# Two per-row scalars move to ScalarE, weight pieces to VectorE, and the first loads to another queue, in a fused attention and feed-forward kernel

## The chip, the cores and the metric

The kernel runs on one core of one Trainium2 chip. The metric is the device time of one execution in microseconds. A core has TensorE (PE in the profile), VectorE (DVE), ScalarE (ACT), GpSimd (POOL) and SyncE (SP). They share an on-chip memory and 16 DMA engines, and run their own instruction streams, tied together by semaphores only. DMAs are issued by SyncE or, after the change, also by ScalarE.

## What is computed

```python
scores = scale * np.matmul(q, k.transpose(0, 1, 3, 2))      # 4 batches, 8 heads, 576 x 64
kth = np.partition(scores, -32, axis=-1)[..., -32:-31]
scores = np.where(scores >= kth, scores, -1000000000.0)
scores = scores - np.max(scores, axis=-1, keepdims=True)
attn = np.exp(scores)
attn = attn / (np.sum(attn, axis=-1, keepdims=True) + 1e-09)
x = np.matmul(attn, v)                                      # -> 2304 tokens x 512
h = x @ w_in                                                # 512 x 2048
x = (h * (1.0 / (1.0 + np.exp(-1.702 * h)))) @ w_out        # 2048 x 512
return ((x @ w1) * (x @ w2) @ w3) @ w_out2                  # 1024 wide; w3 @ w_out2 is made once
```

Everything is float32. The large products are made of float16 pairs: a number is split into a high part and a low part (what the high part leaves), and three products of parts replace one of float32.

## The kernel before

**Slots.** The attention has 144 tiles of 128 rows (queries of two heads by 576 keys). The program of every engine is written out as one `step(slot)` after another, from slot -9 to the end, and `Tile(slot - n)` says which tile an engine works on there. In one slot:

- TensorE computes the scores of tile slot+2, then the units of the feed-forward layers that `units_in(slot)` gives, and every few slots `weigh_values`, which multiplies the values by transposed probabilities.
- ScalarE computes `penalise` for tile slot-2 (line 833: a large penalty wherever a score is under the 32nd largest), copies the scores of tile slot+2 out of the accumulators (822), makes the high part of the probabilities of slot-3 (860) and the exponentials of slot-2 (842).
- VectorE searches the 32 largest scores of a row in seven passes (1061 to 1081), four for tile slot and three for tile slot-1, and inverts the sum of exponentials of slot-3 (`invert`, 1089). It also makes the gates (1102, 1107) and the low parts of x (1114, 1231).
- GpSimd adds a small number to the sum of slot-3 (`add_eps`, 1315), subtracts the penalty for slot-2 (1298), makes the low part of the probabilities of slot-3 (1326, 1328) and of the gates (1350), and last scales the largest and the 32nd largest score of tile slot-1 (`scale_edges`, 1306). Both scaled numbers stand in `edges`. `penalise` of the next slot needs them.
- SyncE sends probabilities through a transposing DMA (488, 492) and issues all loads and stores.

**Stages.** Slots up to about 5 fill the pipeline. In slots 7 to 22 TensorE multiplies w3 by w_out2 (707), and eight `set_magnitudes` steps on ScalarE (994), each with a sum on TensorE (692) one slot later and a maximum on VectorE (1120) two slots later, bound the sizes of w1, w_in and w2. From slot 23 the feed-forward units run, the first chunk in float32 out of `w_in_whole` and `w_out_whole`. Slots 23 to 50 handle 28 **pieces** of the weights, one each (`SPLIT_SLOTS`): SyncE loads a piece of 512 KB one slot ahead into one of two buffers `stage` (535), ScalarE makes its high part (`high_piece`, 951) and from piece 12 also its scaled copy (953), and GpSimd in the next slot makes its low part (`low_piece`, 1361), for the first 12 after a scaling of its own (1356). A buffer is free when its low part is done. The first 12 pieces are then stored (543), for later use through `w_ring`. From slot 54 on only attention and feed-forward units are left, and after the last tile only units.

**The first loads.** `start_loads` on SyncE (slot 0) issues queries, keys, values, w_out2 (`wo_sb`, 574), half of w3 (`w_T`, 566), the second group of queries and keys, the other half of w3 and w1 (514). w_in follows at slot 11 (501), w2 at slot 13.

## Time and profile before

| | us |
|---|---|
| median of three runs (lowest, highest) | 1151.74 (1151.63, 1154.53) |
| the profiled execution, its own time | 1151.04 |
| its span in the trace | 1149.2 |
| TensorE, matmuls busy | 971.0 (84%) |
| VectorE busy | 858.8 (75%) |
| GpSimd busy | 768.6 (67%) |
| ScalarE busy | 691.8 (60%) |

Busy time is that of instructions only, not of waiting ones. A share of the span mixes stages with different limits, so the views to read are those by stage. Slots are placed in time by the first search of their tile on VectorE (line 1061): slot 0 at 11.4 us, slot 23 at 154.7, slot 41 at 309.7, slot 54 at 422.8, slot 143 at 989.0.

### The profile page before, as it was taken

What the parts mean: (1) busy time and instruction counts of PE and PEld (TensorE: products, weight loads), DVE (VectorE), ACT (ScalarE), POOL (GpSimd) and SP (SyncE); (2) the same over time, 40 slices, a digit from 0 to 9 for tenths busy, and PEclk for the clock granted to TensorE, in tenths of its full rate; (3) what the DMA queues carried; (4) which work ended last, traced back from release to release, by engine and by line L of the source; (5) the groups of instructions that cost most, each with busy time, mean ns of one, the idle gap of its engine ahead of it and who ended that gap; (6) DMA issues with size and microseconds to landing.
All of it is one profiled execution on the core that took longest, in us unless ns stands there. A gap on an engine that the chain in (4) does not pass through costs nothing.

```text
span 1149.2 us, 21883 instructions
## 1 busy us (share of the span) xinstructions
PE 971.0 (84%) x7676; PEld 659.9 (57%) x7676; DVE 858.8 (75%) x1944; ACT 691.8 (60%) x1334; POOL 768.6 (67%) x956
## 2 busy tenths in 40 slices
PE   3578888646667799898979998989799989999989
PEld 0234345424435567666646776666567766777767
DVE  5996887555886789989888999899889999722010
ACT  4666665466677756766666667666766676534112
POOL 2774578577788886877778868777788688723101
PEclk9998998777879899999989999999899999999999
DMA  9786259757445765576535755755355536543244
GB/s 292 178 241 168 60 155 289 200 131 189 102 104 134 216 135 130 108 197 140 122 73 142 143 132 111 203 139 136 63 145 138 133 70 163 99 118 87 62 138 143
DMA packets 252110, 164.50 MB, mean 143 GB/s; under 512 B 195936, under 2 KB 208224, under 8 KB 251488
## 3 DMA queue, kind: packets, MB, share of 16 engines
q1 hardware_dynamic: 252000, 163.10, 57.7%
q8 instruction: 61, 1.00, 0.4%
q14 instruction: 49, 0.40, 0.1%
HBM read 102.76 MB, written 13.11 MB: 101 GB/s over the span
## 4 chain that ended last, share of the span: by engine, by line
PE 31%; POOL 25%; ACT 14%; issue 11%; DMA 9%; DVE 8%; SPq 1%; ACTq 0%; POOLq 0%; DVEq 0%
PE ff_ps L715 23%; POOL prob_rows L1328 6%; DMA probs_T<-prob_rows 6%; POOL g_low L1350 5%; POOL scores L1326 5%; ACT prob_rows L860 4%; PE x_T_ps L669 3%; ACT scores L822 3%; DMA v_rows<-v_rows_in 2%; POOL v_low L1335 2%; PE scores_ps L650 2%; POOL ab_low L1350 2%; PE ff_ps L707 2%; DVE search L1066 1%; ACT penalty L833 1%
## 5 line engine op out<-in xcount | busy, mean ns | idle before, releaser
L1298 POOL TENSOR_TENSOR scores<-scores,penalty 128x576 f32<-128x576 f32 x144 | 203.6, 1414 | 117.8 <-ACT penalty L833 117.8
L833 ACT ACTIVATE penalty<-scores,edges 128x576 f32<-128x576 f32 x144 | 111.3, 773 | 227.0 <-POOL edges L1306 226.5
L715 PE MATMUL ff_ps<-x_high,w_ring 128*128 128x288 f16 x1024 | 199.3, 289 | 13.7 <-DVE gate L1107 5.1
L1328 POOL TENSOR_TENSOR prob_rows<-scores,prob_rows 128x576 f16<-128x576 f32 x144 | 184.5, 1281 | 12.0
L650 PE MATMUL scores_ps<-keys,queries 64*64 64x288 f32 (+1 forms) x1280 | 112.3, 460 | 69.5 <-ACT scores L822 60.2
L1326 POOL TENSOR_SCALAR scores<-scores,inverse_total 128x576 f32<-128x576 f32 x144 | 107.8, 748 | 84.9 <-ACT prob_rows L860 81.4
L715 PE MATMUL ff_ps<-x_T_high,w_in_high 128*128 128x288 f16 x448 | 133.0, 297 | 32.1 <-DVE gate L1102 25.4
L715 PE MATMUL ff_ps<-x_low,w_ring 128*128 128x288 f16 x512 | 147.8, 289 | 0.0
L715 PEld LDWEIGHTS ff_ps<-x_high,w_ring 128*128 128x128 f16 x1024 | 101.0, 99 | 55.8 <-issue 20.9
L715 PE MATMUL ff_ps<-x_T_low,w_in_high 128*128 128x288 f16 x448 | 132.4, 296 | 0.0
L715 PE MATMUL ff_ps<-x_T_high,w_in_low 128*128 128x288 f16 x448 | 132.1, 295 | 0.0
L715 PE MATMUL ff_ps<-g_high,w_out_high 128*128 128x288 f16 x448 | 129.3, 289 | 2.5 <-POOL w_out_low L1361 2.5
L715 PE MATMUL ff_ps<-g_low,w_out_high 128*128 128x288 f16 x448 | 129.0, 288 | 0.0
L715 PE MATMUL ff_ps<-g_high,w_out_low 128*128 128x288 f16 x448 | 129.0, 288 | 0.0
L860 ACT ACTIVATE prob_rows<-scores,inverse_total 128x576 f16<-128x576 f32 x144 | 110.6, 768 | 10.6 <-DVE inverse_total L1089 7.0
L1061 DVE MAX8 top<-scores 128x8 f32<-128x576 f32 x144 | 108.0, 750 | 11.4 <-ACT scores L822 11.4
L842 ACT ACTIVATE scores<-scores,edges 128x576 f32<-128x576 f32 x144 | 110.5, 768 | 6.8 <-POOL scores L1298 6.7
L1089 DVE RECIPROCAL inverse_total<-total_eps 128x1 f32<-128x1 f32 x144 | 22.4, 155 | 118.5 <-POOL total_eps L1315 117.6
L1069 DVE MAX8 top<-search 128x8 f32<-128x576 f32 x144 | 108.1, 751 | 0.1
L1081 DVE MAX8 top<-search 128x8 f32<-128x576 f32 x144 | 106.8, 742 | 0.0
L1066 DVE MATCH_REPLACE8 search<-top,scores 128x576 f32<-128x576 f32 x144 | 106.8, 742 | 0.0
L1078 DVE MATCH_REPLACE8 search<-top,search 128x576 f32<-128x576 f32 x144 | 106.8, 742 | 0.0
(118 smaller groups left out, 2172.1 us busy)
## 6 DMA issues: line engine op xcount, KB each, us to landing
w_ring<-second_weights SPq DMA_DIRECT2D x192, 256.0 KB, 2.9
queries<-q_T SPq DMA_DIRECT2D x32, 288.0 KB, 4.5
keys<-k_T SPq DMA_DIRECT2D x8, 576.0 KB, 6.8
out<-y_out SPq DMA_DIRECT2D x32, 144.0 KB, 2.8
v_rows<-v_rows_in SPq DMA_DIRECT2D x4, 1024.0 KB, 6.6
w_T<-w_T_in SPq DMA_DIRECT2D x2, 2048.0 KB, 19.9
second_weight<-w SPq DMA_DIRECT2D x2, 2048.0 KB, 17.0
w_in_whole<-w_in SPq DMA_DIRECT2D x1, 4096.0 KB, 13.4
```

Of the source, the lines that this page charges most:

```text
L650: last = nc.tensor.matmul(ps[col:col + queries.stop - queries.start, half, 0:HALF], qx[part, t.g, i, queries], kx[part, t.g, i, :], start= ...
L715: last = nc.tensor.matmul(out, stationary[i], moving[j], start=first and n == 0, stop=last_one and n == 2)
L833: act.activation(pen[:, :], sc[:, t.ring(RING), :], ACT.Relu, bias=thr[:, r:r + 1], scale=-PENALTY).then_inc(pen_done, 1)
L842: act.activation(row, row, ACT.Exp, bias=negm[:, r:r + 1], scale=SCALE, accum_out=total[:, r:r + 1]).then_inc(exp_done, 1)
L860: act.activation(rows[:, rows_place(t), 0, 0:S], sc[:, t.ring(RING), :], ACT.Copy, scale=rinv[:, r:r + 1]).then_inc(prob_high, 1)
L1061: nc.vector.max(tops[:, 0:8], row).then_inc(search_a, 1)
L1066: nc.vector.match_replace(rest, tops[:, 0:8], row, FLOOR).then_inc(search_a, 1)
L1069: nc.vector.max(tops[:, 8:16], rest).then_inc(search_a, 1)
L1078: nc.vector.match_replace(rest, tops[:, 16:24], rest, FLOOR).then_inc(search_b, 1)
L1298: pool.tensor_tensor(row, row, pen[:, :], ALU.subtract).then_inc(masked_done, 1)
L1326: pool.tensor_scalar(row, row, rinv[:, r:r + 1], 1.0, ALU.mult, ALU.mult).then_inc(norm_done, 1)
L1328: pool.tensor_tensor(rows[:, rows_place(t), 1, 0:S], row, rows[:, rows_place(t), 0, 0:S], ALU.subtract).then_inc(prob_low, 1)
```

## The change

1. `scale_edges` on GpSimd goes. `set_edges` on ScalarE takes its place, two activations on one column each, at the head of a slot. The two columns have a semaphore each.
2. `add_eps` on GpSimd moves from the head of the next slot to behind `low_probs`.
3. w_out2, w3, w1 and w_in are loaded by DMAs that ScalarE issues before its first slot; w2 by ScalarE at slot 9.
4. The magnitudes move from slots 11 to 19 to slots 7 to 15, the pieces from 23 to 50 to 19 to 48. SyncE loads a piece in the slot in which it is split.
5. The low part of a piece is made on VectorE, with the scaling in the same instruction; the scalings on GpSimd (1356) and ScalarE (953) go.
6. On ScalarE, the exponentials move ahead of `high_xt`, and a piece's high part moves to the end of the slot. On VectorE `low_xt` moves behind a search and a gate.

```diff
-MAGNITUDE_SLOTS = {11: 0, 12: 1, 14: 2, 15: 3, 16: 4, 17: 5, 18: 6, 19: 7}
+MAGNITUDE_SLOTS = {7: 0, 8: 1, 9: 2, 10: 3, 12: 4, 13: 5, 14: 6, 15: 7}
-W_IN_SCALE_SLOT, AB_SCALE_SLOT = 20, 22
+W_IN_SCALE_SLOT, AB_SCALE_SLOT = 17, 18
-SPLIT_SLOTS = {23 + i: i for i in range(28)}
+SPLIT_SLOTS = {first + i: number + i for first, number, n in ((19, 0, 8), (27, 8, 4), (32, 12, 8), (41, 20, 8))
+               for i in range(n)}
...
@@ sync
             def start_loads():
                 load_q(0, 0)
                 load_k(0, 0)
                 sp.wait_ge(zeros_set, 2)
                 load_v(0)
-                sp.dma_start(wo2[:, :, :], wo2_d.rearrange("(j p) n -> p j n", p=P)).then_inc(w3_loaded, 16)
-                load_w3(0)
                 load_q(0, 1)
                 load_k(0, 1)
-                load_w3(1)
-                see_second(0)
...
-                if slot == 11:
-                    load_w_in()
-                if slot == 13:
-                    see_second(1)
...
-                if slot + 1 in SPLIT_SLOTS:
-                    load_piece(SPLIT_SLOTS[slot + 1])
-                if slot - 1 in SPLIT_SLOTS and SPLIT_SLOTS[slot - 1] < STORED:
-                    store_piece(SPLIT_SLOTS[slot - 1])
+                if slot in SPLIT_SLOTS:
+                    load_piece(SPLIT_SLOTS[slot])
+                if slot - 2 in SPLIT_SLOTS and SPLIT_SLOTS[slot - 2] < STORED:
+                    store_piece(SPLIT_SLOTS[slot - 2])
...
@@ scalar
+            def start_loads():
+                act.wait_ge(q_loaded[0], 32)
+                act.wait_ge(k_loaded[0], 16)
+                act.dma_start(wo2[:, :, :], wo2_d.rearrange("(j p) n -> p j n", p=P)).then_inc(w3_loaded[0], 16)
+                load_w3(0)
+                load_w3(1)
+                see_second(0)
+                load_w_in()
...
+            def set_edges(t):
+                if not t.exists():
+                    return
+                act.wait_ge(search_b, 3 * t.n + 3)
+                r = t.ring(4)
+                act.activation(thr[:, r:r + 1], top[:, r, TOP_K - 1:TOP_K], ACT.Copy, scale=PENALTY
+                               ).then_inc(threshold_set, 1)
+                act.activation(negm[:, r:r + 1], top[:, r, 0:1], ACT.Copy, scale=-SCALE).then_inc(maximum_set, 1)
...
-                act.wait_ge(edges_done, t.n + 1)
+                act.wait_ge(threshold_set, t.n + 1)
...
-                if i >= STORED:
-                    act.activation(piece_source(i), piece_source(i), ACT.Copy, scale=piece_scale(i)
-                                   ).then_inc(piece_high, 1)
...
             def step(slot):
                 units, before = units_in(slot), units_in(slot - 1)
+                if slot == 9:
+                    see_second(1)
+                set_edges(Tile(slot - 2))
                 penalise(Tile(slot - 2))
...
                 ready = weighed_in(slot)
+                for u in before[-2:-1]:
+                    high_gate(u)
+                exponentials(Tile(slot - 2))
                 if ready is not None:
                     high_xt(ready)
-                for u in before[-2:-1]:
-                    high_gate(u)
-                if slot in SPLIT_SLOTS:
-                    high_piece(SPLIT_SLOTS[slot])
-                exponentials(Tile(slot - 2))
...
                 if slot in MAGNITUDE_SLOTS:
                     set_magnitudes(MAGNITUDE_SLOTS[slot])
+                if slot in SPLIT_SLOTS:
+                    high_piece(SPLIT_SLOTS[slot])
...
@@ vector
+            def low_piece(i):
+                dve.wait_ge(piece_high, i + 1)
+                for u in range(2) if i < STORED else (slice(0, PIECE),):
+                    last = nc.vector.scalar_tensor_tensor(piece_place(i, 1)[:, u], piece_source(i)[:, u], piece_scale(i),
+                                                          piece_place(i, 0)[:, u], ALU.mult, ALU.subtract)
+                last.then_inc(piece_low[i % 2], 1)
...
                 search(new, 2)
                 search(old, 6)
-                ready = weighed_in(slot)
-                if ready is not None:
-                    low_xt(ready)
+                if slot - 1 in SPLIT_SLOTS:
+                    low_piece(SPLIT_SLOTS[slot - 1])
...
@@ gpsimd
             def step(slot):
                 before = units_in(slot - 1)
-                add_eps(Tile(slot - 3))
                 subtract_penalty(Tile(slot - 2))
                 low_probs(Tile(slot - 3))
-                if slot - 1 in SPLIT_SLOTS:
-                    low_piece(SPLIT_SLOTS[slot - 1])
+                add_eps(Tile(slot - 2))
                 for u in before:
                     low_gate(u)
                 if slot - 1 in V_SPLITS:
                     low_v(*V_SPLITS[slot - 1])
-                scale_edges(Tile(slot - 1))
```

The order moves at three places. The first is the start of ScalarE's program. The names `wo_sb`, `w_T`, `second_weight` and `w_in_whole` are w_out2, w3, w1 and w_in. Before:

```order
L1042 ACTIVATE tanh<-ones 128x1
L822 ACTIVATE scores<-scores_ps 128x576 x3
L972 ACTIVATE probs_T,peaks<-v_rows 128x2x256 x2
L822 ACTIVATE scores<-scores_ps 128x576
L972 ACTIVATE probs_T,peaks<-v_rows 128x2x256 x2
```

And in the changed kernel:

```order
L1055 ACTIVATE tanh<-ones 128x1
L812 DMA wo_sb<-wo 128x8x512
L806 DMA w_T<-w_T_in 128x8x512 x2
L801 DMA second_weight<-w 128x4x1024
L795 DMA w_in_whole<-w_in 128x4x2048
L824 ACTIVATE scores<-scores_ps 128x576 x3
```

Five DMAs stand ahead of the first copy of scores, on which every search waits.

The second place is GpSimd in a slot with a piece that is stored later. Before:

```order
L1306 TENSOR_TENSOR edges<-top,edge_scales 128x2
L1315 TENSOR_SCALAR total_eps<-total 128x1
L1298 TENSOR_TENSOR scores<-scores,penalty 128x576
L1326 TENSOR_SCALAR scores<-scores,inverse_total 128x576
L1328 TENSOR_TENSOR prob_rows<-scores,prob_rows 128x576
L1356 TENSOR_SCALAR piece<-piece,scale 128x2x4x128
L1361 TENSOR_TENSOR piece_split_more<-piece,piece_split_more 128x2x512
L1306 TENSOR_TENSOR edges<-top,edge_scales 128x2
```

And in the changed kernel, the slots from 19 on:

```order
L1330 TENSOR_SCALAR total_eps<-total 128x1
L1322 TENSOR_TENSOR scores<-scores,penalty 128x576
L1341 TENSOR_SCALAR scores<-scores,inverse_total 128x576
L1343 TENSOR_TENSOR prob_rows<-scores,prob_rows 128x576
L1330 TENSOR_SCALAR total_eps<-total 128x1
```

Both piece instructions and the edges are gone, and the sum of exponentials no longer stands behind them.

The third place is VectorE in a slot with a piece, in the changed kernel (before, the same searches stand there with no piece between them):

```order
L1075 MAX top<-scores 128x8
L1089 MAX top<-search 128x8
L1103 RECIPROCAL inverse_total<-total_eps 128x1
L1080 MATCH_REPLACE search<-top,scores 128x576
L1092 MATCH_REPLACE search<-top,search 128x576
L1083 MAX top<-search 128x8
L1095 MAX top<-search 128x8
L1252 SCALAR_TENSOR_TENSOR piece_split<-piece,scale,piece_split 128x512 x2
L1086 MATCH_REPLACE search<-top,search 128x576
```

The low part stands between the last search of one tile and the fourth pass of the next.

## Rows read from the trace of the kernel before

**Rows 1.** Windows by stage: us, start:end, length, busy time per engine.
```profile
11.40:154.70 143.30, 103.66 (x500) 43.04 (x501) 120.48 (x273) 93.14 (x158) 82.50 (x106) 0.95 0.65 177
154.70:309.70 155.00, 102.35 (x545) 67.88 (x544) 107.18 (x248) 94.14 (x155) 113.97 (x116) 0.81 0.73 187
309.70:422.80 113.10, 84.03 (x659) 56.64 (x659) 80.68 (x178) 80.46 (x143) 97.38 (x104) 0.86 0.61 149
422.80:994.00 571.20, 531.41 (x4763) 374.56 (x4757) 523.70 (x1191) 378.83 (x781) 439.46 (x575) 0.99 0.57 130
11.40:84.90 73.50, 45.08 (x216) 16.77 (x216) 68.70 (x157) 49.37 (x86) 47.01 (x59) 0.98 0.81 236
884.10:994.00 109.90, 103.00 (x923) 74.05 (x920) 103.51 (x235) 72.16 (x149) 85.79 (x115) 1.00 0.53 118
```

**Rows 2.** Waits over the span: who waited <- for whom: total, times, longest.
```profile
ACT penalty L833 <- POOL edges L1306: 226.5, 115, 4.8
...
DVE inverse_total L1089 <- POOL total_eps L1315: 117.6, 75, 6.8
```

**Rows 3.** Waits of VectorE in the window 422.8 to 994 us.
```profile
DVE inverse_total L1089 <- POOL total_eps L1315: 39.5, 41, 2.4
```

**Rows 4.** Timeline of GpSimd, one slot with a piece: start, length, instruction, idle before.
```profile
175.69 0.19 POOL L1306 TENSOR_TENSOR edges<-top,edge_scales 128x2 f32<-128x2 f32 x1
175.98 0.19 POOL L1315 TENSOR_SCALAR total_eps<-total 128x1 f32<-128x1 f32 x1
176.78 1.41 POOL L1298 TENSOR_TENSOR scores<-scores,penalty 128x576 f32<-128x576 f32 x1 [0.61 <-ACT penalty L833]
179.37 0.75 POOL L1326 TENSOR_SCALAR scores<-scores,inverse_total 128x576 f32<-128x576 f32 x1 [1.19 <-ACT prob_rows L860]
180.21 1.28 POOL L1328 TENSOR_TENSOR prob_rows<-scores,prob_rows 128x576 f16<-128x576 f32 x1
181.46 1.12 POOL L1356 TENSOR_SCALAR piece<-piece,scale 128x1024 f32<-128x1024 f32 x1
182.67 2.13 POOL L1361 TENSOR_TENSOR piece_split_more<-piece,piece_split_more 128x1024 f16<-128x1024 f32 x1
184.76 0.19 POOL L1306 TENSOR_TENSOR edges<-top,edge_scales 128x2 f32<-128x2 f32 x1
```

**Rows 5.** Timeline of VectorE, first search of two slots running.
```profile
69.52 0.75 DVE L1061 MAX8 top<-scores 128x8 f32<-128x576 f32 x1
...
74.40 0.75 DVE L1061 MAX8 top<-scores 128x8 f32<-128x576 f32 x1
```

**Rows 6.** Groups of instructions: operation, shapes xcount | busy, mean ns of one | idle.
```profile
L1231 DVE SCALAR_TENSOR_TENSOR x_low<-x_out,x_scale,x_high 128x1152 f16<-128x1152 f32 x8 | 14.0, 1755 | 1.2 <-ACT x_high L934 1.2
...
L1042 ACT ACTIVATE tanh<-ones 128x1 f32<-128x1 f32 x1 | 0.2, 202 | 0.0
```

**Rows 7.** DMA queues and issues: count, size of each, us to landing.
```profile
piece<-w SPq DMA_DIRECT2D x8, 512.0 KB, 4.2
```

**Rows 8.** Timeline of SyncE's DMA queue at the start: start, length, issue.
```profile
3.65 0.59 SPq L574 DMA_DIRECT2D wo_sb<-wo  x1
4.28 4.64 SPq L566 DMA_DIRECT2D w_T<-w_T_in  x1
8.97 6.54 SPq L461 DMA_DIRECT2D queries<-q_T  x2
...
16.66 6.33 SPq L514 DMA_DIRECT2D second_weight<-w  x1
```

**Rows 9.** Windows of the first 40 us; the last number is GB/s.
```profile
0.00:8.92 8.92, 0.00 (x0) 0.00 (x0) 0.00 (x0) 1.49 (x2) 1.95 (x12) 1.00 0.72 206
8.92:15.50 6.58, 3.79 (x36) 0.97 (x40) 3.95 (x8) 2.11 (x4) 0.00 (x0) 1.00 1.05 350
15.50:22.99 7.49, 3.61 (x24) 0.81 (x24) 7.49 (x17) 5.72 (x15) 1.60 (x2) 1.00 1.06 353
22.99:40.00 17.01, 4.44 (x26) 1.42 (x26) 16.80 (x44) 9.95 (x17) 11.36 (x15) 1.00 1.11 315
```

More of the change, by code:

```diff
@@ L362, in build @@
     piece_low = [sem("piece_low0"), sem("piece_low1")]
-    piece_scaled, piece_stored = sem("piece_scaled"), [sem(f"piece_stored{i}") for i in range(4)]
-    edge_set = sem("edge_set")
+    piece_stored = [sem(f"piece_stored{i}") for i in range(4)]
     ident_set, zeros_set = sem("ident_set"), sem("zeros_set")
@@ L508, in load_w_out @@
                              ).then_inc(w_out_loaded, 16)
-            def see_second(n):
-                if n == 1:
-                    sp.wait_ge(magnitudes_set, 2)
-                sp.dma_start(weight2[:, :, :], (w1_d, w2_d)[n].rearrange("(k p) n -> p k n", p=P)).then_inc(w1_seen, 16)
             def load_piece(i):
-                wait(sp, piece_low[i % 2], i // 2)
+                wait(sp, piece_low[i % 2], (i // 2))
                 dst = stage[:, i % 2, :]
@@ L561, in store_y @@
                              ).then_inc(y_stored[u.i], 16)
-            def load_w3(half):
-                cols = slice(half * FF2 // 2, (half + 1) * FF2 // 2)
-                sp.dma_start(w3t[:, :, cols], w3t_d.rearrange("(j p) i -> p j i", p=P)[:, :, cols]).then_inc(w3_loaded, 16)
             def start_loads():
@@ L754, in unit @@
                         for low in piece_low:
-                            pe.wait_ge(low, (STORED + 4 + u.i // 2) // 2)
+                            pe.wait_ge(low, ((STORED + 4 + u.i // 2) // 2))
                     operands = [([w[:, k, u.i * P:(u.i + 1) * P] for w in w_in], [x[:, k, :] for x in xt])
@@ L762, in unit @@
                             for low in piece_low:
-                                pe.wait_ge(low, (STORED + PIECES) // 2 + u.part + 1)
+                                pe.wait_ge(low, ((STORED + PIECES) // 2 + u.part + 1))
                     operands = [([w[:, m, u.i * P:(u.i + 1) * P] for w in w_out], [g[:, m, :] for g in gt])
@@ L814, in _, with load_w_in, see_second, load_w3 @@
         def _(act):
+            def load_w_in():
+                act.dma_start(w_in_whole[:, :, :], w_in_d.rearrange("(k p) n -> p k n", p=P)).then_inc(w_in_loaded, 16)
+            def see_second(n):
+                if n == 1:
+                    act.wait_ge(magnitudes_set, 2)
+                act.dma_start(weight2[:, :, :], (w1_d, w2_d)[n].rearrange("(k p) n -> p k n", p=P)).then_inc(w1_seen, 16)
+            def load_w3(half):
+                cols = slice(half * FF2 // 2, (half + 1) * FF2 // 2)
+                act.dma_start(w3t[:, :, cols], w3t_d.rearrange("(j p) i -> p j i", p=P)[:, :, cols]).then_inc(w3_loaded[half], 16)
+            def start_loads():
[6 more added lines that the diff above has]
+                load_w_in()
             def copy_scores(t):
@@ L1043, in _ @@
             act.wait_ge(zeros_set, 2)
+            start_loads()
             for slot in all_slots():
@@ L1272, in step @@
                     gate(u)
+                ready = weighed_in(slot)
+                if ready is not None:
+                    low_xt(ready)
                 if slot in V_BOUNDS:
@@ L1298, in subtract_penalty @@
                 pool.tensor_tensor(row, row, pen[:, :], ALU.subtract).then_inc(masked_done, 1)
-            def scale_edges(t):
-                if not t.exists():
-                    return
-                pool.wait_ge(search_b, 3 * t.n + 3)
-                r = t.ring(4)
-                pool.tensor_tensor(edges[:, r, :], top[:, r, 0:TOP_K:TOP_K - 1], edge_scales[:, :], ALU.mult
-                                   ).then_inc(edges_done, 1)
             def add_eps(t):
@@ L1380, in _ @@
             pool.memset(rows[:, :, :, S:ROW].rearrange("p b a k -> p (b a) k"), 0.0).then_inc(zeros_set, 1)
-            for i, factor in enumerate((-SCALE, PENALTY)):
-                pool.memset(edge_scales[:, i:i + 1], factor).then_inc(edge_set, 1)
-            pool.wait_ge(edge_set, 2)
             pool.memset(ident[:, :], 0.0).then_inc(ident_set, 1)
```

27 lines of the change are left out of this document (8 added, 19 removed).

## The prediction

> **What bounds the kernel now.** I read the busy time by stage first, then the waits, then one slot on GpSimd. The stages are [rows 1]. From 422.8 to 994 us TensorE is busy 531.41 and VectorE 523.70 of 571.20 us: both are near their limit, at a granted clock of 0.99. From 154.7 to 422.8 us, the stage with the pieces, neither is: of 268.1 us VectorE is busy 107.18 + 80.68 = 187.9, TensorE 186.4, GpSimd 211.4. The reader is to see there that no engine is full and yet the slots are long: a loop through several engines sets them.
>
> The waits name the loop. ScalarE's penalty waits 226.5 us in all for GpSimd's edges, and VectorE's inverse 117.6 us for GpSimd's sum with epsilon [rows 2]. One slot of GpSimd shows how it closes [rows 4]: edges at 175.69, sum at 175.98, then 0.61 us idle for ScalarE's penalty (which needs those edges), the subtraction 1.41, 1.19 us idle for the high probabilities, 0.75 + 1.28 for the low ones, 1.12 + 2.13 for the piece, and the next edges at 184.76: 9.07 us. The edges and the sum are ready to be made much earlier; they stand behind everything else in GpSimd's order. VectorE alone would need 4.88 us for such a slot: that is the distance between two first searches where nothing holds it [rows 5].
>
> **The change part by part.** The sum is made against the profiled execution, 1151.0 us (span 1149.2 and 1.8 around it), which is within 0.1% of the median of the runs.
>
> *Edges and sum with epsilon off GpSimd's tail.* GpSimd loses 0.19 us a slot and, more, the 0.61 us in which it waited on its own edges through ScalarE. The sum then follows the low probabilities of the slot before, so the inverse should find it ready, and the 117.6 us of waits [rows 2] lose their cause. What is late next is VectorE itself, or TensorE. ScalarE gains two one-column activations a slot. The one in the trace took 202 ns [rows 6], so 0.40 us a slot. ScalarE is busy 378.8 us in the 90 slots of the last big stage [rows 1], 4.2 a slot; with 4.6 it stays under VectorE's 5.8, which covers it. Where that cover is gone (the slots with three gates) it costs up to 0.4 each.
> The Trainium skill (ScalarE: Activation LUTs, section "What ACT_TABLE_LOAD costs") puts a fixed part of about 280 ns on an activation that reads a column as its bias; by that the two would cost 0.56 us a slot as an estimate. The trace's 202 ns is for one without such a bias and is what I use; by the page's figure ScalarE's mean would be 4.8 and the sum the same.
>
> *Pieces.* GpSimd loses 1.12 + 2.13 us a slot [rows 4], ScalarE the scaled copy of 16 pieces. VectorE gains one pass of 1024 columns. The nearest row is the low part of x2, the same operation on 1152 columns, 1755 ns [rows 6]: 1755 x 1024 / 1152 = 1.56 us. The first 12 pieces take two instructions of 512; I add nothing, the upper bound is one more fixed part, about 0.1 us. 28 x 1.56 = 43.7 us of VectorE, none of it hidden if VectorE is the bound. So a slot with a piece goes from the loop's 8 to 9 us to 4.88 + 1.56 = 6.44 plus gates and scales.
> The load of a piece is now issued only in the slot of its split, but the buffer is free from the slot before, and landing took 4.2 us [rows 7] against the rest of a slot ahead of ScalarE's copy at its end. I cost it at nothing; VectorE and ScalarE's other work hides it. Behind ScalarE's wait for it stand the next edges, penalty and score copy, and VectorE's next searches wait for those if it grows past some 10 us.
> SyncE's own order loses two w loads and gains nothing; its transposes no longer wait behind them.
>
> *Sum by stage.* If VectorE is the bound, a stage takes its work divided by how full it can be. Where it was the bound before it was full to 68.70/73.50 = 0.935 (slots 0 to 14) and 103.51/109.90 = 0.942 (the last period) [rows 1]. I take 0.935.
> - 11.4 to 154.7 us: 120.48 + 3 pieces x 1.56 = 125.2; /0.935 = 133.9 instead of 143.3: -9.4. (The magnitudes only change slots here; their work on TensorE and VectorE is the same.)
> - 154.7 to 422.8: 187.9 + 25 x 1.56 = 226.9; /0.935 = 242.6 instead of 268.1: -25.5. TensorE's 186.4 is well under it.
> - 422.8 to 994: 523.7/0.935 = 560.1 instead of 571.2: -11.1. TensorE's 531.4 still fits. The wait for the sum there is 39.5 us [rows 3], so this counts on under a third of it; the rest is likely to turn into waits for TensorE.
> - The tail after 994 is TensorE's and stays.
> Together -46.0 us.
>
> *The first loads, now ahead of ScalarE's first copy.* This is the cost that the diff does not announce. SyncE's queue shows what issuing large loads in a row does [rows 8]: the first (w_out2) took 0.59 us, the next one 4.64, then 6.54 for two of queries, later 6.33 for w1. The issuer was held. From the rates [rows 9] 1.84 MB had moved by 8.92 us, 4.14 by 15.50 and 6.78 by 22.99. Issued ahead of the load that was accepted at those times were 4.46, 6.85 and 9.84 MB, so 2.6, 2.7 and 3.1 MB were outstanding: a queue seems to take the next load only when about 2.8 MB of earlier ones are left. SyncE had nothing to do meanwhile. ScalarE has. It issues w_out2, two halves of w3 and w1 (8.4 MB) and then w_in, so w_in is accepted when 8.4 - 2.8 = 5.6 MB have moved, and SyncE's own 1.6 MB that are left at that time share the engines: 7.2 MB at about 0.34 MB/us [rows 9] is 21 us from its start at about 9.9 us (the first keys land shortly after the first window of [rows 9]), so at 31 us. ScalarE's first copy, which feeds the search that began at 11.4 us, slips by about as much as 31 is over 11: **+20 us**, with VectorE idle and nothing to cover it. Bounds: 3 us if each issue takes 0.59; +41 if ScalarE is held until all 14 MB have landed. I take the middle, as it is what SyncE's rows show.
> The Trainium skill speaks against this part: by DMA: Bandwidth & Descriptors, section "Issuing engines are not separate DMA queues", DMAs from different engines run on the same 16 DMA engines and another issuer only saves the time to initiate, usually small. By "usually small" the cost would be the 3 us bound; the rows at the start speak for more.
>
> Sum: 1151.0 - 46.0 + 20 = 1125.0.
>
> **The rivals.**
> - *The issue is short.* ScalarE is not held (its queue takes 12.6 MB as it comes). For it: SyncE's first large load was accepted in 0.59 us. Against: three of its later issues were not [rows 8]. 1125 - 17 = 1108.
> - *ScalarE takes GpSimd's place in the steady stage.* The two activations and the copy for each gate fill it, and 571.2 us stays. For: its slots with three tanh and three copies. Against: 4.6 us mean. 1125 + 11 = 1136.
> - *Fuller than before.* With the loop gone both engines overlap better, 0.96 instead of 0.935: 130.4, 236.4 and 545.5 us, -70 + 20. 1101.
> - *VectorE waits in the piece stage* for high parts, about as long as before for the sum, and it keeps its 268.1 us. 1125 + 25 = 1150.
> - *Slower.* The one mechanism: a piece's load lands late, ScalarE waits for it at the end of its slot, and edges, penalty and the score copy of the next slot wait behind it. The place is the 28 piece slots. Low part of piece i-2, load, high part, low part of piece i make a ring of two slots. Its slack is about 7 us over the 4.2 of landing [rows 7], so it decides from a landing of some 11 us. w1 was held 6.33 us at its issue alone [rows 8] while other traffic ran, and GpSimd's slots now come faster. At 14 us a slot takes 1.5 more: 28 x 1.5 = 42. 1125 + 42 = 1167.
>
> **How the numbers follow.** About 0.3% (3.5 us) is what a measurement of this kernel can tell from no change. Chances: the forecast 0.42, issue short 0.15, ScalarE full 0.12, fuller 0.08, VectorE waits 0.09, slower 0.14. Faster by over 0.3%: 0.42 + 0.15 + 0.12 + 0.08 and half of the 1150 case, 0.81. Within: 0.05. Slower: 0.14. The range of 8 in 10 goes from 1100, which takes in the short issue and most of the fuller case, to 1150; the slower case lies outside.
>
> **What would show it.** ScalarE's first copy of scores at about 31 us (right), under 15 (the short issue), over 45 (held to the end). A distance of 7.5 to 8 us between first searches where pieces are, and VectorE busy over 0.93 of the stretch from slot 23 to slot 54. The wait of the inverse for GpSimd under 20 us in total, of the penalty for its edges near what VectorE's last search leaves. The wait of the high part for the load of a piece under 1 us each. It would be wrong if VectorE waits for `piece_high`, or if its new pass takes much over 1.6 us.

## The result and the profile after

The changed kernel takes 1087.4 us (median of four runs, 1086.8 to 1087.78) against 1152.11 us before: a ratio of 0.9453, 95% interval 0.943 to 0.9476. Faster, as forecast, but by 65 us (63 between the two profiled executions) and not by 26; the time lies under the range.

The first two lines are from the page of the changed kernel: busy time, and the shares by engine of the chain that ended last.

```profile
PE 951.4 (88%) x7672; PEld 650.2 (60%) x7676; DVE 894.4 (82%) x1984; ACT 712.5 (66%) x1606; POOL 690.3 (64%) x770
...
PE 46%; DVE 28%; issue 10%; POOL 6%; DMA 4%; ACT 4%; ACTq 2%; SPq 1%; DVEq 0%; POOLq 0%
```

VectorE is busy 82% of the span where it was 75%, and ScalarE has 712.5 us of work where it had 691.8. Next the windows by stage, with the columns of [rows 1]. Stages are cut at the same slots: 0, 23, 41, 54, 144.

```profile
28.70:170.70 142.00, 100.53 (x495) 41.23 (x499) 126.17 (x279) 102.75 (x206) 80.55 (x84) 0.94 0.56 154
170.70:301.50 130.80, 99.37 (x542) 66.19 (x542) 129.65 (x275) 93.10 (x189) 74.83 (x73) 0.85 0.80 213
301.50:393.40 91.90, 80.95 (x686) 54.55 (x688) 91.76 (x187) 68.18 (x152) 76.06 (x78) 0.94 0.68 169
393.40:932.50 539.10, 522.71 (x4738) 371.74 (x4735) 520.11 (x1192) 403.59 (x962) 424.79 (x484) 1.00 0.61 138
```

In the piece stage (170.7 to 393.4 us, 222.7 us long) VectorE is busy 129.65 + 91.76 = 221.4 us, 0.994 of it; before it was 187.9 of 268.1. In the last big stage it is busy 520.11 of 539.10 us, 0.965, and TensorE 522.71, 0.970: neither can be called the bound there alone. By stage, in us:

| kernel | first search | slots 0 to 15 | 15 to 23 | 23 to 54 | 54 to 144 | rest |
|---|---|---|---|---|---|---|
| before | 11.4 | 84.9 | 58.4 | 268.1 | 571.2 | 155.2 |
| changed | 28.7 | 87.1 | 54.9 | 222.7 | 539.1 | 153.5 |
| difference | +17.3 | +2.2 | -3.5 | -45.4 | -32.1 | -1.7 |

The slots are placed by the first search of their tile; slot 144 is put 5 us after slot 143. The start of ScalarE answers to [rows 8]; ACTq is its DMA queue:

```profile
9.09 0.42 ACTq L812 DMA_DIRECT2D wo_sb<-wo  x1
9.53 10.42 ACTq L806 DMA_DIRECT2D w_T<-w_T_in  x2
19.98 5.31 ACTq L801 DMA_DIRECT2D second_weight<-w  x1
25.32 2.60 ACTq L795 DMA_DIRECT2D w_in_whole<-w_in  x1
27.96 0.65 ACT L824 ACTIVATE scores<-scores_ps 128x576 f32<-128x576 f32 x1 [25.73 <-issue]
```

ScalarE issued its five DMAs from 9.09 to 27.92 us, and its first copy of scores starts at 27.96. The first DMA took 0.42 us, the two halves of w3 10.42 together, w1 5.31, w_in 2.60. Two waits answer to [rows 2]; the wait of the penalty for GpSimd's edges is gone with the edges:

```profile
DVE inverse_total L1103 <- POOL total_eps L1330: 30.7, 18, 6.5
...
DVE top L1075 <- ACT scores L824: 28.7, 1, 28.7
```

The inverse's wait for the small sum fell from 117.6 to 30.7 us. The second line is VectorE's wait for the first copy of scores, 28.7 us from the start of the span.

One slot of GpSimd, answering to [rows 4]:

```profile
202.37 1.41 POOL L1322 TENSOR_TENSOR scores<-scores,penalty 128x576 f32<-128x576 f32 x1 [3.83 <-ACT penalty L845]
204.86 0.74 POOL L1341 TENSOR_SCALAR scores<-scores,inverse_total 128x576 f32<-128x576 f32 x1 [1.09 <-ACT prob_rows L873]
205.69 1.28 POOL L1343 TENSOR_TENSOR prob_rows<-scores,prob_rows 128x576 f16<-128x576 f32 x1
207.06 0.73 POOL L1330 TENSOR_SCALAR total_eps<-total 128x1 f32<-128x1 f32 x1
209.44 1.41 POOL L1322 TENSOR_TENSOR scores<-scores,penalty 128x576 f32<-128x576 f32 x1 [1.64 <-ACT penalty L845]
```

The slot is 209.44 - 202.37 = 7.07 us from subtraction to subtraction, where it was 9.07 from edges to edges, and GpSimd is idle in it. The sum with epsilon follows the low probabilities at once. The groups of the new and moved instructions:

```profile
L1330 POOL TENSOR_SCALAR total_eps<-total 128x1 f32<-128x1 f32 x144 | 37.5, 261 | 13.8 <-ACT scores L855 1.0
...
L833 ACT ACTIVATE edges<-top 128x1 f32<-128x1 f32 x144 | 28.1, 195 | 33.4 <-DVE top L1095 32.6
...
L835 ACT ACTIVATE edges<-top 128x1 f32<-128x1 f32 x144 | 27.3, 190 | 0.0
...
L1252 DVE SCALAR_TENSOR_TENSOR w_out_low<-piece,scale,w_out_high 128x1024 f16<-128x1024 f32 x8 | 14.6, 1830 | 0.0
...
L1252 DVE SCALAR_TENSOR_TENSOR piece_split<-piece,scale,piece_split 128x512 f16<-128x512 f32 x12 | 12.1, 1045 | 0.0
L1252 DVE SCALAR_TENSOR_TENSOR w_in_low<-piece,scale,w_in_high 128x1024 f16<-128x1024 f32 x8 | 11.3, 1415 | 0.0
...
L1252 DVE SCALAR_TENSOR_TENSOR piece_split_more<-piece,scale,piece_split_more 128x512 f16<-128x512 f32 x12 | 10.8, 941 | 0.0
```

### The profile page after: what moved, and what is told of

It reads as the page before. It is cut to its first block, busy times and chain, and to the rows that moved or that the text cites. A ratio compares the mean times of both kernels' runs of the same rounds, so it can differ in the third digit from the quotient of the medians.

```text
span 1086.0 us, 22149 instructions
## 1 busy us (share of the span) xinstructions
PE 951.4 (88%) x7672; PEld 650.2 (60%) x7676; DVE 894.4 (82%) x1984; ACT 712.5 (66%) x1606; POOL 690.3 (64%) x770
## 4 chain that ended last, share of the span: by engine, by line
PE 46%; DVE 28%; issue 10%; POOL 6%; DMA 4%; ACT 4%; ACTq 2%; SPq 1%; DVEq 0%; POOLq 0%
PE ff_ps L692 37%; DVE search L1092 4%; DVE search L1080 4%; DVE search L1086 3%; PE x_T_ps L646 3%; DVE top L1083 3%; PE scores_ps L627 3%; DVE top L1075 3%; DVE gate L1116 2%; PE ff_ps L684 2%; POOL scores L1322 2%; DMA v_rows<-v_rows_in 1%; DVE top L1095 1%; POOL g_low L1365 1%; POOL scores L1341 1%
## 5 line engine op out<-in xcount | busy, mean ns | idle before, releaser
L692 PE MATMUL ff_ps<-x_high,w_ring 128*128 128x288 f16 x1024 | 196.8, 288 | 7.5 <-DVE x_low L1245 3.8
L1343 POOL TENSOR_TENSOR prob_rows<-scores,prob_rows 128x576 f16<-128x576 f32 x144 | 187.0, 1299 | 12.0
L1341 POOL TENSOR_SCALAR scores<-scores,inverse_total 128x576 f32<-128x576 f32 x144 | 110.8, 769 | 89.3 <-ACT prob_rows L873 88.2
L627 PE MATMUL scores_ps<-keys,queries 64*64 64x288 f32 (+1 forms) x1280 | 109.2, 449 | 64.6 <-ACT scores L824 55.4
L692 PE MATMUL ff_ps<-x_T_high,w_in_high 128*128 128x288 f16 x448 | 130.4, 291 | 22.9 <-DVE gate L1116 18.2
L1075 DVE MAX8 top<-scores 128x8 f32<-128x576 f32 x144 | 107.8, 748 | 28.7 <-ACT scores L824 28.7
L692 PE MATMUL ff_ps<-x_T_low,w_in_high 128*128 128x288 f16 x448 | 130.0, 290 | 0.0
L873 ACT ACTIVATE prob_rows<-scores,inverse_total 128x576 f16<-128x576 f32 x144 | 110.8, 769 | 27.4 <-DVE inverse_total L1103 25.8
L824 ACT ACTIVATE scores<-scores_ps 128x576 f32<-128x576 f32 x144 | 92.2, 640 | 54.9 <-PE scores_ps L627 28.6
L1083 DVE MAX8 top<-search 128x8 f32<-128x576 f32 x144 | 107.8, 748 | 0.1
L1365 POOL TENSOR_TENSOR g_low<-gate,g_high 128x288 f16<-128x288 f32 x112 | 86.7, 801 | 31.7 <-ACT g_high L931 29.2
L1089 DVE MAX8 top<-search 128x8 f32<-128x576 f32 x144 | 106.4, 739 | 0.0
L1095 DVE MAX8 top<-search 128x8 f32<-128x576 f32 x144 | 106.4, 739 | 0.0
## 6 DMA issues: line engine op xcount, KB each, us to landing
w_T<-w_T_in ACTq DMA_DIRECT2D x2, 2048.0 KB, 21.7
second_weight<-w ACTq DMA_DIRECT2D x2, 2048.0 KB, 15.2
```

What stands on the lines that cost most here:

```text
L627: last = nc.tensor.matmul(ps[col:col + queries.stop - queries.start, half, 0:HALF], qx[part, t.g, i, queries], kx[part, t.g, i, :], start= ...
L692: last = nc.tensor.matmul(out, stationary[i], moving[j], start=first and n == 0, stop=last_one and n == 2)
L873: act.activation(rows[:, rows_place(t), 0, 0:S], sc[:, t.ring(RING), :], ACT.Copy, scale=rinv[:, r:r + 1]).then_inc(prob_high, 1)
L1075: nc.vector.max(tops[:, 0:8], row).then_inc(search_a, 1)
L1083: nc.vector.max(tops[:, 8:16], rest).then_inc(search_a, 1)
L1089: nc.vector.max(tops[:, 16:24], rest).then_inc(search_b, 1)
```

## Experiments

All ratios are against the kernel before, run on the same chip in the same series. "B" is the kernel before, "C" the changed one. Stages are in the table behind the single runs.

**B with the edges alone on ScalarE.**

```diff
...
+                set_edges(Tile(slot - 2))
                 penalise(Tile(slot - 2))
...
-                scale_edges(Tile(slot - 1))
```

> The kernel before with the edges alone on ScalarE. Theory L1 (only the idle 0.61 us of GpSimd per slot and its 0.19 go, the sum with epsilon still stands behind everything): the last big stage falls from 571 us by about 10, the piece stage by about 15, total about 1125. Rival L2 (the edges were the whole loop): the last big stage falls by 27 as with both edits.

1122.61 us, ratio 0.9763 (0.9743 to 0.9782). The last big stage fell by 19.7 us, between the two expectations: edges alone bring most of what that stage gained.

**B with edges and epsilon.** As above, and

```diff
-                add_eps(Tile(slot - 3))
                 subtract_penalty(Tile(slot - 2))
                 low_probs(Tile(slot - 3))
+                add_eps(Tile(slot - 2))
```

> The kernel before, with only the edges moved to ScalarE and the sum with epsilon behind the low probabilities. Theory L (the loop through GpSimd is the bound of both large stages): the stage after slot 54 falls from 571 us to about 540, as in the changed kernel, and the piece stage (slots 23 to 54, 268 us) by some 20 although GpSimd keeps the pieces, in all about 1100. Rival P (the pieces are what matters, and these two edits bring what the prediction gave them): 571 falls to about 560, the piece stage by under 8, in all about 1135.

1150.59 us, ratio 1.001 (0.9994 to 1.0026): no gain at all. The last big stage did fall to 544.5 us, as theory L has it, but the piece stage rose from 268.1 to 296.6. The timelines of this run show why. GpSimd:

```profile
201.13 1.28 POOL L1330 TENSOR_TENSOR prob_rows<-scores,prob_rows 128x576 f16<-128x576 f32 x1
205.05 0.19 POOL L1317 TENSOR_SCALAR total_eps<-total 128x1 f32<-128x1 f32 x1 [2.64 <-ACT scores L852]
205.33 1.12 POOL L1358 TENSOR_SCALAR piece<-piece,scale 128x1024 f32<-128x1024 f32 x1
206.53 2.13 POOL L1363 TENSOR_TENSOR piece_split<-piece,piece_split 128x1024 f16<-128x1024 f32 x1
```

and ScalarE at the same time:

```profile
202.98 1.15 ACT L961 ACTIVATE piece_split<-piece,scale 128x1024 f16<-128x1024 f32 x1 [2.48 <-DMA piece<-w]
204.03 0.76 ACT L852 ACTIVATE scores<-scores,edges 128x576 f32<-128x576 f32 x1
204.69 0.19 ACT L852 ACTIVATION_READ_ACCUMULATOR scores<-scores,edges 128x1 f32 x1
```

GpSimd is done with the low probabilities at 202.4 and then stands for 2.64 us, since its next instruction, the small sum, needs the exponentials of 204.03. These stand behind the high part of a piece, which had waited 2.48 us for its load. Only then does GpSimd come to the piece. In the whole run the sum waited 79.4 us for the exponentials (1.0 in the changed kernel).

**The same with ScalarE's new order.**

```diff
...
+                exponentials(Tile(slot - 2))
                 if ready is not None:
                     high_xt(ready)
-                if slot in SPLIT_SLOTS:
-                    high_piece(SPLIT_SLOTS[slot])
-                exponentials(Tile(slot - 2))
...
                 if slot in MAGNITUDE_SLOTS:
                     set_magnitudes(MAGNITUDE_SLOTS[slot])
+                if slot in SPLIT_SLOTS:
+                    high_piece(SPLIT_SLOTS[slot])
```

> The kernel before with the edges on ScalarE, the sum with epsilon behind the low probabilities, and ScalarE's new order (exponentials ahead of the copy of x, a piece's high part at the slot's end); pieces still on GpSimd. Theory X (in the run without the new order GpSimd's sum stood waiting 67.2 us for exponentials that stood behind ScalarE's wait for a piece's load): the piece stage, slots 23 to 54, falls from 296.6 us to 245 or less, the last big stage stays at 544, in all under 1105. Rival Y (GpSimd's own work of about 7 us a slot plus gates holds the stage): it stays over 270, in all over 1120.

1114.55 us, ratio 0.9685 (0.966 to 0.9709). The piece stage came back to 259.0 us: the sum's wait for the exponentials fell from 79.4 to 1.0 us. Theory X has the cause of the rise, but its number was too good by 14, and 9 us less than before is all that three edits brought there.

**The same and SyncE's loads of pieces one slot later.**

```diff
-                if slot + 1 in SPLIT_SLOTS:
-                    load_piece(SPLIT_SLOTS[slot + 1])
-                if slot - 1 in SPLIT_SLOTS and SPLIT_SLOTS[slot - 1] < STORED:
-                    store_piece(SPLIT_SLOTS[slot - 1])
+                if slot in SPLIT_SLOTS:
+                    load_piece(SPLIT_SLOTS[slot])
+                if slot - 2 in SPLIT_SLOTS and SPLIT_SLOTS[slot - 2] < STORED:
+                    store_piece(SPLIT_SLOTS[slot - 2])
```

> The kernel before with edges, epsilon and ScalarE's order as changed, and also SyncE's loads of pieces in the slot itself and stores two slots on. Pieces on GpSimd, old slots. Theory Q: the wait for probs_T goes, the piece stage falls from 259.0 us to about 240, total about 1097. Rival T: it stays within 4 us of 259, total about 1113.

1088.3 us, ratio 0.9454 (0.9432 to 0.9476), the piece stage 231.6 us. This is the changed kernel's time with no piece work on VectorE, no moved slots and no moved loads.

**B with SyncE's edit alone.** The last diff, on the kernel before.

> The kernel before, with one edit: SyncE issues a piece's load in the slot in which it is split and its stores two slots on. Theory Q (SyncE's wait for a free buffer, released by GpSimd's last step of a slot, stood ahead of the next transposes): the waits of the loads for GpSimd's low parts (129 us in all before) fall under 60, TensorE's wait for probs_T falls from 29.3 us to about 10, the piece stage from 268.1 us to about 245, total about 1130. Rival G (in the kernel before the loop through GpSimd's edges sets the slot at 8 to 9 us, and the transposes hide behind it): total within 5 us of 1151.

1137.42 us, ratio 0.9892 (0.9874 to 0.9909), the piece stage 253.7 us and nothing elsewhere. SyncE's waits for a free buffer in the kernel before:

```profile
SPq L535 <- POOL w_in_low L1361: 46.0, 8, 8.0
SPq L535 <- POOL w_out_low L1361: 32.5, 6, 11.2
SPq L535 <- POOL piece_split_more L1361: 29.7, 6, 14.5
SPq L535 <- POOL piece_split L1361: 20.9, 6, 6.5
```

and with the one edit:

```profile
SPq L535 <- POOL w_in_low L1361: 13.6, 8, 8.4
SPq L535 <- POOL piece_split_more L1361: 13.3, 6, 4.9
...
SPq L535 <- POOL piece_split L1361: 10.8, 6, 2.0
...
SPq L535 <- POOL w_out_low L1361: 7.5, 6, 4.5
```

129.1 us in all fell to 45.2. TensorE's wait for the transposed probabilities, before:

```profile
PE x_T_ps L669 <- DMA probs_T<-prob_rows: 29.3, 11, 9.5
```

and with the edit:

```profile
PE x_T_ps L669 <- DMA probs_T<-prob_rows: 9.6, 6, 3.2
```

A load needs the buffer of the piece two before. Issued a slot ahead, it waited for GpSimd's last step of the running slot, and the next transposes stood behind that wait in SyncE's program. A slot later 45.2 us of that wait are left.

**C with that edit undone.** The same diff in reverse.

> The changed kernel with SyncE issuing a piece's load one slot ahead and its stores one slot earlier again, as before. Theory Q (the loads stand in SyncE's queue ahead of the transposes that TensorE waits for, 28.1 us in the run with edges, epsilon and order): TensorE's wait for probs_T comes back and the piece stage goes from 222.7 us to about 240, total about 1103. Rival: the load ahead saves ScalarE its waits for pieces (about 25 us in all there), no change or a gain, total 1080 to 1088.

1090.51 us, ratio 0.948 (0.9462 to 0.9499), which overlaps the changed kernel's interval. TensorE's wait for probs_T rose from 5.3 to 24.8 us, but the piece stage only to 228.0, where theory Q had 240. SyncE's loads waited 71.6 us for VectorE's low parts, against 115.4 for GpSimd's in the run with three edits: the wait is shorter, and why it costs so little more is not shown. The edit is worth 14.4 us of the piece stage in B, 27.4 behind the three engine edits, and 5.3 where VectorE has the pieces.

**B with the low parts alone on VectorE.** ScalarE's scaled copies go too.

```diff
...
@@ vector
                 search(old, 6)
+                if slot - 1 in SPLIT_SLOTS:
+                    low_piece(SPLIT_SLOTS[slot - 1])
...
@@ gpsimd
-                if slot - 1 in SPLIT_SLOTS:
-                    low_piece(SPLIT_SLOTS[slot - 1])
```

> The kernel before, with only the low parts of the pieces on VectorE. Theory L: the stage after slot 54 stays at 571 us, the piece stage loses part of its 268 (GpSimd's slot of 9.07 us loses 3.25, the loop stays), about 20, in all about 1130. Rival P: the piece stage gets the whole 45 us that the changed kernel shows there, in all about 1107.

1125.88 us, ratio 0.9808 (0.9778 to 0.9837). Piece stage 242.2 us (-25.9), last big stage 569.4: theory L on both counts.

**C with the low parts back on GpSimd.** The diff above in reverse, behind `add_eps`.

> The changed kernel with the low parts of the pieces back on GpSimd (and ScalarE's scaled copies). Theory V (VectorE is full at 0.99 in the piece stage, GpSimd with 1.41 + 0.75 + 1.28 + 0.19 + 3.25 plus gates would be about as full): the piece stage goes from 222.7 us to 225 to 245, total 1090 to 1110. Rival (GpSimd has room, VectorE's 48.8 us come back): under 1080.

1092.31 us, ratio 0.9488 (0.9455 to 0.9522). The piece stage is 232.0 us, as theory V has it: with everything else changed, the edit that alone brings 25.9 us there is worth 9.3. The interval overlaps the changed kernel's.

**C with ScalarE's old order.** The diff of ScalarE's order in reverse.

> The changed kernel with ScalarE's old order: a piece's high part ahead of the exponentials, the copy of x too. Theory X (the sum with epsilon on GpSimd, and so VectorE's inverse, waits for exponentials that then stand behind a wait for a piece's load, as in the run with edges and epsilon alone, where it cost 37.6 us of the piece stage): the stage goes from 222.7 us to 245 or more, total over 1105; the last big stage stays. Rival (VectorE's part makes loads early enough for it not to matter): total under 1092.

1093.97 us, ratio 0.9492 (0.9457 to 0.9526). The small sum waited 50.1 us for exponentials again, so theory X's wait is there, but it cost only 7 us of the piece stage, not 22, and the interval overlaps the changed kernel's. The number of theory X fails. That GpSimd has no pieces to do behind the wait any more is the likely reason; no run shows it by itself.

**C with the old slots.**

```diff
-MAGNITUDE_SLOTS = {7: 0, 8: 1, 9: 2, 10: 3, 12: 4, 13: 5, 14: 6, 15: 7}
+MAGNITUDE_SLOTS = {11: 0, 12: 1, 14: 2, 15: 3, 16: 4, 17: 5, 18: 6, 19: 7}
-W_IN_SCALE_SLOT, AB_SCALE_SLOT = 17, 18
+W_IN_SCALE_SLOT, AB_SCALE_SLOT = 20, 22
...
+SPLIT_SLOTS = {23 + i: i for i in range(28)}
...
-                if slot == 9:
+                if slot == 13:
                     see_second(1)
```

> The changed kernel with the old slots: magnitudes at 11 to 19, pieces at 23 to 50, w2 at slot 13. Theory S (of the piece stage's 45 us about 27 are due to the schedule: without low parts on VectorE the changed kernel still needs only 232.0 us there, the kernel before with the same engine edits 259.0): slots 23 to 54 go from 222.7 to about 245 and the total to about 1105. Rival T (the schedule shifts work only, four pieces and their 7 us of VectorE from before slot 23 to behind it): 230 and a total within 3 us of 1087.

1089.01 us, ratio 0.9463 (0.9443 to 0.9483). Slots 23 to 54 took 226.3 us, slots 0 to 23 139.7 instead of 142.0. Theory S falls: the moved slots only move work from one stage to another.

**C with the first loads on SyncE.**

```diff
...
@@ sync, start_loads
                 load_v(0)
+                sp.dma_start(wo2[:, :, :], wo2_d.rearrange("(j p) n -> p j n", p=P)).then_inc(w3_loaded[0], 16)
+                load_w3(0)
                 load_q(0, 1)
                 load_k(0, 1)
+                load_w3(1)
+                see_second(0)
+                load_w_in()
...
+                if slot == 9:
+                    see_second(1)
...
@@ scalar
-            start_loads()
```

> The changed kernel, with the first loads issued by SyncE again, w_in the last of them, w2 by SyncE at slot 9. Theory H (ScalarE was held by its own issues from 9.1 to 27.96 us, and that is lost time): the first copy of scores is back at 10.7 us and the total falls by about 17, to 1070. Rival: the transposes then stand behind 12.6 MB in SyncE's queue and the first weighing of values waits for them; the gain is given back in slots 5 to 15, total 1080 to 1090.

1074.72 us, ratio 0.9365 (0.9344 to 0.9386). The first search is back at 11.1 us, but slots 0 to 15 take 96.0 us instead of 87.1. Both theories hold in part. SyncE's queue:

```profile
23.08 0.62 SPq L555 DMA_DIRECT2D w_in_whole<-w_in  x1
28.43 5.79 SPq L488 DMA_TRANSPOSE probs_T<-prob_rows  x1
34.26 16.02 SPq L492 DMA_TRANSPOSE probs_T<-prob_rows  x2
```

The first transpose took 5.79 us to issue and the next two ended 16.02 us after the start of their row, behind w_in at 23.08. In the kernel before, where w_in comes later, the same row took 7.27 us, and in the next run, with w_in in ScalarE's queue, 16.84: an early w_in goes with slow transposes in either queue. The moved magnitudes fall into the same slots, and no run parts the two.

**C with ScalarE's issues spread.**

```diff
                 load_w3(0)
-                load_w3(1)
-                see_second(0)
-                load_w_in()
...
+                if slot == 1:
+                    load_w3(1)
+                if slot == 3:
+                    see_second(0)
+                if slot == 5:
+                    load_w_in()
                 if slot == 9:
                     see_second(1)
```

> The changed kernel, with ScalarE's issues spread: w_out2 and the first half of w3 at the start, the second half at slot 1, w1 at slot 3, w_in at slot 5. Theory H: each issue finds a queue with room and takes under 1 us, the first copy is at about 11 us, total about 1070. Rival: the queue is still full at slots 1 and 3 and ScalarE is held there instead, total over 1078.

1078.5 us, ratio 0.9389 (0.9361 to 0.9417).

```profile
8.55 0.44 ACTq L812 DMA_DIRECT2D wo_sb<-wo  x1
9.02 0.60 ACTq L806 DMA_DIRECT2D w_T<-w_T_in  x1
...
13.92 5.05 ACTq L806 DMA_DIRECT2D w_T<-w_T_in  x1
...
23.32 0.99 ACTq L801 DMA_DIRECT2D second_weight<-w  x1
...
30.76 0.37 ACTq L795 DMA_DIRECT2D w_in_whole<-w_in  x1
```

The third DMA, at slot 1, still took 5.05 us to issue, of which ScalarE stood idle for 3.25; the later ones took under 1 us. The first search came at 10.7 us as theory H has it, but slots 0 to 15 took 97.7 us, and the total is the rival's. What the start gained was lost in those slots, and not in the issues at slots 3 and 5.

**A version meant to beat both:** C with w_out2, w3 and w1 from SyncE as before, w_in from ScalarE.

```diff
-MAGNITUDE_SLOTS = {7: 0, 8: 1, 9: 2, 10: 3, 12: 4, 13: 5, 14: 6, 15: 7}
-W_IN_SCALE_SLOT, AB_SCALE_SLOT = 17, 18
+MAGNITUDE_SLOTS = {7: 0, 8: 1, 11: 2, 12: 3, 13: 4, 14: 5, 15: 6, 16: 7}
+W_IN_SCALE_SLOT, AB_SCALE_SLOT = 17, 19
...
@@ sync, start_loads
                 load_v(0)
+                sp.dma_start(wo2[:, :, :], wo2_d.rearrange("(j p) n -> p j n", p=P)).then_inc(w3_loaded[0], 16)
+                load_w3(0)
                 load_q(0, 1)
                 load_k(0, 1)
+                load_w3(1)
+                see_first()
...
@@ scalar
+                if slot == 6:
+                    load_w_in()
                 if slot == 9:
                     see_second(1)
```

> A version meant to beat both: the changed kernel, with w_out2, w3 and w1 issued by SyncE as before, w_in by ScalarE at slot 6 into its own empty queue, and the magnitudes of w_in from slot 11 on. Theory H: ScalarE is not held at the start (first copy at 10.7 us) and slots 0 to 15 take about 87 us as in the changed kernel, not the 96 and 98 of the two runs in which all loads stand early, total about 1068. Rival (w_in on the second queue slows the transposes as much wherever it stands): slots 0 to 15 take 95 us, total about 1076.

1071.37 us, ratio 0.9314 (0.9289 to 0.9338), clear of the changed kernel's interval and of the two runs before, though not of the next one's. First search at 10.5 us, slots 0 to 15 88.2, as theory H has it.

**Everything but the first loads and the slots.** B with the four diffs of the ladder, the low parts on VectorE, and `low_xt` behind the gate as in the change.

> The whole change but for the first loads and the slots: loads from SyncE as before, magnitudes and pieces in the old slots, everything else as changed. Sum of what the runs gave: first search at 10.5 us, slots 0 to 15 78.5, 15 to 23 62, 23 to 54 225, then 538 and 154, total 1068 to 1072. Theory H: the early loads and slots of the change cost more (17.3 us at the start) than they bring, so this beats the changed kernel by 15 to 20 us. Rival: the low parts on VectorE need the earlier pieces, total over 1080.

1076.24 us, ratio 0.9351 (0.9328 to 0.9374): 11 us under the changed kernel, so the early loads and slots cost more than they bring, by less than the 15 to 20 expected. From the changed kernel with the old slots (1089.01 us) this run differs in the loads alone: issued by ScalarE at the start, they put the first search back by 18.5 us, of which 4.8 are regained by slot 23, and cost about 13 us in all. The windows of slots 23 to 54 and 54 to 144 of this run:

```profile
155.80:380.30 224.50, 176.29 (x1208) 117.96 (x1210) 223.52 (x465) 165.69 (x344) 154.44 (x150) 0.91 0.78 206
380.30:920.50 540.20, 523.95 (x4756) 372.67 (x4754) 519.34 (x1191) 403.55 (x962) 425.15 (x484) 1.00 0.61 137
```

Stages of the runs, in us, the steps from the kernel before down to the changed one first:

| kernel | first search | 0 to 15 | 15 to 23 | 23 to 54 | 54 to 144 | ratio |
|---|---|---|---|---|---|---|
| B | 11.4 | 84.9 | 58.4 | 268.1 | 571.2 | 1 |
| + edges | 10.9 | 84.0 | 61.2 | 260.9 | 551.5 | 0.9763 |
| + epsilon | 10.6 | 83.2 | 61.9 | 296.6 | 544.5 | 1.001 |
| + ScalarE's order | 11.1 | 78.1 | 66.4 | 259.0 | 546.9 | 0.9685 |
| + SyncE's loads of pieces | 10.2 | 78.5 | 63.3 | 231.6 | 545.2 | 0.9454 |
| + low parts on VectorE (and `low_xt`) | 11.3 | 78.1 | 66.4 | 224.5 | 540.2 | 0.9351 |
| + first loads and slots: C | 28.7 | 87.1 | 54.9 | 222.7 | 539.1 | 0.9453 |
| B, SyncE's loads alone | 10.7 | 85.4 | 61.0 | 253.7 | 572.8 | 0.9892 |
| B, low parts alone | 10.5 | 85.4 | 61.1 | 242.2 | 569.4 | 0.9808 |
| C, old slots | 29.8 | 78.5 | 61.2 | 226.3 | 538.3 | 0.9463 |
| C, first loads on SyncE | 11.1 | 96.0 | 54.8 | 221.7 | 538.1 | 0.9365 |
| C, issues spread | 10.7 | 97.7 | 54.2 | 224.2 | 537.6 | 0.9389 |
| meant to beat both | 10.5 | 88.2 | 57.1 | 219.6 | 537.9 | 0.9314 |

Each row is one execution, and executions of one kernel lie up to 9 us apart. Four runs that undo one edit of C (SyncE's loads of pieces, low parts, ScalarE's order, slots) have intervals that overlap C's, so the 5.3, 9.3, 7.0 and 3.6 us read from their stages of slots 23 to 54 are weak numbers. Each step down the table from B to C is clear of the one before it, and the single edits of B are clear of B.

## Why the prediction was off

Against the 1125.0 us of the forecast the profiled execution (1087.8) is 37.2 us short: 21.0 in the last big stage, 19.9 in the piece stage, 2.7 at the start and 1.7 behind the last tile, less 8.1 that slots 0 to 23 took longer than forecast.

- **VectorE's fullness** is the step that failed, "I take 0.935". It was 0.965 in the last big stage (539.1 us, not 560.1) and 0.994 in the piece stage (222.7, not 242.6). The 0.935, and the 0.942 beside it, came from windows of [rows 1] in which VectorE still waited for GpSimd's small sum. Its idle time is 4.8 us in the first (from 11.4 us) and 6.4 in the second (from 884.1). The waits of the inverse in these two windows of the kernel before:

```profile
DVE inverse_total L1089 <- POOL total_eps L1315: 4.4, 2, 2.8
...
DVE inverse_total L1089 <- POOL total_eps L1315: 4.7, 7, 1.7
```

  So the figure was in the main made of what the change removes. The prediction also took it that of the 39.5 us of this wait in the last big stage most was "likely to turn into waits for TensorE". Nearly all of it was gained instead: the wait went to 20.3 us with the edges moved, 10.0 with epsilon too and 7.8 in the changed kernel, and the stage lost 19.7, 7.0 and, by the rest of the change, 5.4 us: -32.1 against -11.1 forecast. In the piece stage fullness makes some 14 of the 19.9 us; the rest is VectorE's work, 221.4 us where 226.9 were forecast.
- **SyncE's order** was costed at nothing: of the piece's load, now issued a slot later, the prediction says "I cost it at nothing", and of SyncE's order that it "gains nothing". It is worth 14.4 us of the piece stage alone and 27.4 with the engine edits, but 5.3 in the changed kernel. The wait was to be seen ahead of the change, under the queue's own waits. That ScalarE would not wait for a piece's load over 1 us missed as well: it waited for 16 of the 28, 32.7 us in all and 4.0 at the longest, but with VectorE busy 0.994 of the stage this stayed hidden.
- **The first loads** were right in mechanism and near in size: +20 forecast, +17.3 measured, ScalarE held to 27.96 us and not to 31. The estimate counted outstanding bytes, which was coarse. What it left out is that a part comes back: about 13 us is their cost over the whole run. The Trainium skill (DMA: Bandwidth & Descriptors, section "Issuing engines are not separate DMA queues") calls the time to initiate a DMA usually small relative to the DMA itself. The trace does not agree for loads issued in a row: the five issues held ScalarE 18.8 us, 10.42 of them for the two halves of w3, whose data landed 21.7 us after their issue in the median.
- **A piece on VectorE**: 1.56 us forecast; the groups show 1.42 for w_in, 1.83 for w_out and 1.8 to 2.0 for the two instructions of the first 12. Together 48.8 us, not 43.7, so the gain came in spite of this term. VectorE's other work in the piece stage shrank all the same; why was not tried.
- **ScalarE's load**: right. Two small activations of 195 and 190 ns a slot (202 taken), covered. The 0.56 us that the prediction works out by the Trainium skill (ScalarE: Activation LUTs, section "What ACT_TABLE_LOAD costs") does not apply: its 280 ns are for an activation that reads a column as its bias, and these two read none.
- **Slots 0 to 23**: -9.4 forecast, -1.3 measured, since the inverse did not find its sum ready here. VectorE is idle 15.8 us of the 142.0, and 15.2 of them are its wait for GpSimd's sum (21.9 before). In the slot shown, ScalarE stood 4.97 us waiting for a product of w3 and w_out2, so its penalty came late, then GpSimd's subtraction and sum, then the inverse:

```profile
133.09 0.60 ACT L1049 ACTIVATE w3o_out<-ff_ps 128x512 f32<-128x512 f32 x1 [4.97 <-PE ff_ps L684]
...
135.27 1.40 POOL L1322 TENSOR_TENSOR scores<-scores,penalty 128x576 f32<-128x576 f32 x1 [5.69 <-ACT penalty L845]
...
139.07 0.16 DVE L1103 RECIPROCAL inverse_total<-total_eps 128x1 f32<-128x1 f32 x1 [2.66 <-POOL total_eps L1330]
```

  This is read from the trace; no run took that wait away. These 15.2 us are half of the 30.7 that the inverse still waited in all, where the prediction looked for under 20.
- **The rivals**: the short issue and a full ScalarE did not come, and a piece's load landed in 4.4 to 5.4 us (medians), not in 11 or 14. "Fuller than before" did come, with a chance of 0.08 and a size too small: 0.96 gives 1101.

That the parts do not add is shown by the runs: in the piece stage the low parts bring 25.9 us alone and 7.1 as the last engine edit, SyncE's edit 14.4 alone and 27.4 behind three others, and edges with epsilon cost 28.5 until ScalarE's order is changed too.

## What to carry to other kernels

How full an engine is while a loop holds it is no estimate of how full it gets when the loop is gone; forecast the stage from its work, and put the old fullness at the slow end of the range. An instruction moved in an in-order engine moves its wait too: ask what the engine does next, and whether the thing waited for stands behind a DMA on its own engine. Large loads belong on a sequencer that has nothing else to do, and a load that waits for a buffer belongs behind the transfers that others are waiting for.

## What was not expected of the hardware

- Of one operation on 1024 columns the group for w_in took 1415 ns in the mean and the group for w_out 1830 ns on VectorE. GpSimd's one-column sum with epsilon took 192 ns before and 261 ns on average after, 0.73 us where it ran beside VectorE's piece (207.06 us in the timeline above). That the two engines slow each other there fits, but was not tried by itself.
- A DMA issued into ScalarE's empty queue took 0.42 us, but the two halves of w3 behind it 10.42 together and w1 5.31: SyncE's rows [rows 8] carried over to ScalarE, which pays for them in work.
